# Reordering the opening levels and moving key/value slots behind down products

## What was changed

On ScalarE and TensorE the levels of groups 1 and 2 now follow each other in the opening, before the values of group 0. ScalarE makes the high parts of pieces 10, 11 and 12 only after the four groups, and GpSimd's low parts of pieces 10, 11 and 12 move to slots (2, 0), (2, 1) and (2, 2). In the first tile odd slots are issued on TensorE after the `down` product of their step instead of before it. VectorE's and SyncE's code stays.

```diff
--- before.py
+++ after.py
@@ -863,13 +863,19 @@
                     act.wait_ge(S["s_updated"], BATCH * PAIRS // 2)
                     slot(0, 0, 0)
             low_weight(EARLY - 1)
-            for gr in range(AHEAD):
-                high_weight(0, EARLY + gr)
-                if gr < AHEAD - 1:
-                    slot(0, (gr + 1) // 2, 2 * ((gr + 1) % 2))
-                first_state(gr)
-                slot(0, gr // 2, 2 * (gr % 2) + 1)
-            high_weight(0, EARLY + AHEAD)
+            high_weight(0, EARLY)
+            slot(0, 0, 2)
+            slot(0, 1, 0)
+            high_weight(0, EARLY + 1)
+            for j in range(2):
+                first_state(j)
+                slot(0, 0, 2 * j + 1)
+            slot(0, 1, 2)
+            for j in range(2):
+                first_state(2 + j)
+                slot(0, 1, 2 * j + 1)
+            for k in range(2, AHEAD + 1):
+                high_weight(0, EARLY + k)
             slot(0, 2, 0)
             high_first_x(slice(0, HALF), 2, "x_early")
             high_weight(0, EARLY + AHEAD + 1)
@@ -1035,8 +1041,12 @@
                         else:
                             up(0, v + 1, f + 2 - FC, False)
                         for i, b, s in FIRST_SLOTS.get(v * FC + f, ()):
-                            slot(i, b, s)
+                            if s % 2 == 0:
+                                slot(i, b, s)
                         down(0, v, f, v == 0)
+                        for i, b, s in FIRST_SLOTS.get(v * FC + f, ()):
+                            if s % 2 == 1:
+                                slot(i, b, s)
 
             def ffn(layer, i):
                 if layer == 0 and is_tile(i, 0):
@@ -1058,13 +1068,17 @@
                 split_weight(k)
                 if k == EARLY - 3:
                     slot(0, 0, 0)
+            keys_values(0, 0, 0, 0, kv_early[0], 2)
             slot(0, 0, 2)
-            for gr in range(AHEAD):
-                b, j = gr // 2, gr % 2
-                keys_values(b // 2, gr, b % 2, j, kv_early[j], 2)
-                values(b // 2, gr, b, j)
-                if gr < AHEAD - 2:
-                    slot(0, (gr + 2) // 2, 2 * ((gr + 2) % 2))
+            slot(0, 1, 0)
+            keys_values(0, 1, 0, 1, kv_early[1], 2)
+            values(0, 0, 0, 0)
+            values(0, 1, 0, 1)
+            slot(0, 1, 2)
+            for j in range(2):
+                pe.wait_ge(S["yt_ready"], j + 1)
+                keys_values(0, 2 + j, 1, j, kv_early[j], 2)
+                values(0, 2 + j, 1, j)
             slot(0, 2, 0)
             up(0, 0, 0, True)
             up(0, 0, 1, True)
@@ -1134,7 +1148,7 @@
 
 EARLY = 8
 
-POOL_WEIGHTS = {(1, 0): (8,), (1, 1): (9,), (1, 2): (10,), (2, 0): (11,), (2, 1): (12,), (2, 3): (13,),
+POOL_WEIGHTS = {(1, 0): (8,), (1, 1): (9,), (2, 0): (10,), (2, 1): (11,), (2, 2): (12,), (2, 3): (13,),
                 (3, 0): (14,), (3, 1): (15,)}
 
 FIRST_WEIGHTS = {0: 14, 2: 15}
```

## The computation

```python
# B=4, H=8, S=768, D=48
for t in range(S):
    kt, vt, rt, wt = (k[:, :, t], v[:, :, t], r[:, :, t], w[:, :, t])
    cur = np.einsum('bhd,bhe->bhde', u[None] * kt, vt)
    y[:, :, t] = np.einsum('bhd,bhde->bhe', rt, state + cur)
    state = wt[:, :, :, None] * state + np.einsum('bhd,bhe->bhde', kt, vt)
x = y.transpose(0, 2, 1, 3).reshape(3072, 384)
h = x @ w_in                                 # 384 x 2048
x = np.where(h > 0, h, np.exp(np.minimum(h, 0)) - 1) @ w_out
h = x @ w_in2
out = (h / (1 + np.exp(-h))) @ w_out2
```

## The kernel as it stood

| what | value |
|---|---|
| median of 3 runs | 996.63 us (996.0 to 997.85) |
| profiled execution | 999.8 us, span 998.0 us |
| TensorE busy | 946.7 us, 95% of the span |
| VectorE, ScalarE, GpSimd busy | 560.9, 512.6, 239.4 us |
| granted TensorE clock, 40 to 60 us | 0.50 of full |
| granted TensorE clock, from 70 us on | 1.00 of full |
| TensorE busy, 60 to 70 us | 5.72 of 10 us |
| TensorE busy, 100 to 120 us | 17.14 of 20 us |
| VectorE busy, 100 to 120 us | 18.49 of 20 us |
| TensorE busy, 200 to 250 us | 50.00 of 50 us |
| nat load issued at 40.77 us, to landing | 8.5 us |

### One profiled run, no edit

One profiled execution on the slowest core, in us unless ns is written; L12 is line 12 of the kernel. 1 busy time (PEld: TensorE's weight loads), 2 busy tenths in 40 slices (PEclk: granted clock), 3 DMA queues, 4 the chain that ended last, 5 costly groups with the idle time before them and its releaser, 6 DMA issues.

```text
span 998.0 us, 25154 instructions
## 1 busy us (share of the span) xinstructions
PE 946.7 (95%) x9584; PEld 777.9 (78%) x9584; DVE 560.9 (56%) x1086; ACT 512.6 (51%) x1458; POOL 239.4 (24%) x175
## 2 busy tenths in 40 slices
PE   4658888999999999999999999999999999999998
PEld 2458787877787877777778888888888888888887
DVE  6948977877787777778634334343343433433433
ACT  3767656765666566666665455443242332322322
POOL 7982655142415514150000022420000000000000
PEclk9769999999999999999999999999999999999999
DMA  9653323343342335332102113301010010010000
GB/s 296 195 153 103 105 70 101 103 141 97 83 127 48 100 80 160 96 84 82 21 10 83 63 48 96 114 14 64 1 63 0 0 63 0 28 35 0 33 1 32
DMA packets 66239, 74.60 MB, mean 75 GB/s; under 512 B 31456, under 2 KB 46176, under 8 KB 64736
## 3 DMA queue, kind: packets, MB, share of 16 engines
q1 hardware_dynamic: 54128, 63.72, 21.2%
q10 hardware_dynamic: 12016, 9.53, 3.5%
HBM read 58.29 MB, written 14.94 MB: 73 GB/s over the span
## 4 chain that ended last, share of the span: by engine, by line
PE 90%; issue 2%; DMA 2%; DVE 2%; POOL 1%; ACT 1%; SPq 1%; POOLq 0%; ACTq 0%; DVEq 0%
PE acc_ps L1022 14%; PE h_ps L1003 13%; PE h_ps L1004 13%; PE h_ps L1005 13%; PE acc_ps L1024 13%; PE acc_ps L1023 13%; PE a_ps L922 3%; PE a_ps L971 2%; PE a_ps L976 2%; PE a_ps L935 1%; PE a_ps L949 1%; PE a_ps L932 1%; DMA nat<-nat_dram 1%; DVE rk L554 1%; SPq L247 1%
## 5 line engine op out<-in xcount | busy, mean ns | idle before, releaser
L1003 PE MATMUL h_ps<-x_hi,win_hi 128*128 128x512 f32 (+1 forms) x624 | 234.9, 376 | 9.8 <-DVE x_lo L597 6.4
L1022 PE MATMUL acc_ps<-g_hi,wout_hi 128*128 128x512 f32 (+1 forms) x624 | 241.7, 387 | 0.0
L618 DVE TENSOR_TENSOR g_lo<-h_ps,g_hi 128x512 fp32r<-128x512 f32 (+1 forms) x208 | 134.7, 648 | 189.7 <-ACT g_hi L796 189.4
L796 ACT CAST g_hi<-h_ps 128x512 fp32r<-128x512 f32 (+1 forms) x208 | 115.3, 554 | 234.2 <-PE acc_ps L1024 210.0
L1004 PE MATMUL h_ps<-x_lo,win_hi 128*128 128x512 f32 (+1 forms) x624 | 233.6, 374 | 0.0
L1005 PE MATMUL h_ps<-x_hi,win_lo 128*128 128x512 f32 (+1 forms) x624 | 233.4, 374 | 0.0
L1024 PE MATMUL acc_ps<-g_hi,wout_lo 128*128 128x512 f32 (+1 forms) x624 | 233.3, 374 | 0.0
L1023 PE MATMUL acc_ps<-g_lo,wout_hi 128*128 128x512 f32 (+1 forms) x624 | 232.6, 373 | 0.0
L1003 PEld LDWEIGHTS h_ps<-x_hi,win_hi 128*128 128x128 f32 x624 | 118.5, 190 | 33.3 <-issue 10.7
L1022 PEld LDWEIGHTS acc_ps<-g_hi,wout_hi 128*128 128x128 f32 x624 | 117.3, 188 | 26.7 <-issue 7.1
L1005 PEld LDWEIGHTS h_ps<-x_hi,win_lo 128*128 128x128 f32 x624 | 118.6, 190 | 20.8
(11 more groups left out here) (94 smaller groups left out, 933.0 us busy)
## 6 DMA issues: line engine op xcount, KB each, us to landing
nat<-nat_dram SPq DMA_DIRECT2D x11, 1152.0 KB, 8.2
rk<-dt_dram SPq DMA_DIRECT2D x24, 448.0 KB, 5.4
stage<-wt_dram SPq DMA_DIRECT2D x19, 384.0 KB, 3.2
wb<-dt_dram SPq DMA_DIRECT2D x24, 224.0 KB, 3.8
v_sb<-v_dram SPq DMA_DIRECT2D x24, 192.0 KB, 3.0
a_sb<-coef_dram SPq DMA_DIRECT2D x288, 2.0 KB
z_dram<-ys SPq DMA_DIRECT2D x6, 768.0 KB, 5.0
xn<-z_dram SPq DMA_DIRECT2D x6, 768.0 KB, 5.3
```

What stands on the lines that cost most here:

```text
L618: nc.vector.tensor_tensor(g_lo[:, f % 2, cols], h_ps[f % 2][:, cols], g_hi[:, f % 2, cols].bitcast(F32), ALU.subtract).then_inc(S["g_lo_re ...
L796: nc.scalar.copy(g_hi[:, f % 2, cols], h_ps[f % 2][:, cols]).then_inc(S["g_hi_ready"], 1)
L1003: nc.tensor.matmul(h, win_hi[:, p, c, of], x_hi[:, c, cols], start=(c == 0), stop=False)
L1022: nc.tensor.matmul(acc, wout_hi[:, f // 2, f % 2, of], hi, start=(f == 0), stop=False)
```

## Expected

After the first tile TensorE was taken as busy without a gap, so shifts in the opening and first tile pass to the end nearly whole: 996.6 + 2.2 (opening) - 5.3 (first tile) = 993.5 us, range 989.5 to 998.3.

## Timing with the edit

About level: a run takes 0.31% more time than it did.

| | before | after |
|---|---|---|
| median of 12 runs | 997.0 us (994.75 to 1000.73) | 1000.44 us (996.58 to 1001.22) |
| ratio after / before | | 1.0031, 95% interval 1.0019 to 1.0043 |
| profiled execution | 999.8 us, span 998.0 us | 998.74 us, span 997.0 us |
| first up product at | 63.86 us | 65.45 us |
| granted clock over the span | 0.985 | 0.981 |

The change makes the kernel 0.31% slower, about 3.1 us; 993.5 us was forecast. So single spans aren't compared here, only places inside them.

What follows compares the result with a forecast made beforehand.

Steps and rivals of the forecast that it cites:

- The request for x goes at about 59.6, the first up product at about 66.0.: Opening, SyncE's queue: x waits behind piece 13, which waits for piece 10's low part at 59.1; before, 57.39 and 63.86 us.
- Its first step: Opening, GpSimd: the product of group 2 needs the nat transfer, issued at 40.77, 8.5 us to landing, so 49.3 us.
- 2.2 us later than before.: Opening: the request for x, and the first up product with it, come 2.2 us later, added to the time.
- the 3 us I gave them: Opening: back-to-back levels put the last store of the second batch about 3 us earlier, hidden by the later request for x.
- I count half: 5.3 us gained.: First tile, TensorE: down products fill 10.6 us of waits ahead of keys and values; half counted, as up products wait for low_g.
- The way to the other side: First tile: VectorE and ScalarE pace it, nothing gained, the opening's 2.2 us stay: 998.8 us; no chance of its own given.

## Review

### Why the prediction was wrong

The main cause, outright: the change makes the low part of weight piece 10 late, and SyncE's queue, which issues in order, holds the load of x behind the load of piece 13 that waits for it; and moving the slots gained next to nothing to set against this. With only that piece put back in its early place the kernel took 993.54 us where the whole change took 1000.58 and the kernel before 996.94, and its first up product came at 58.54 us in place of 65.54.

1. **"The request for x goes at about 59.6, the first up product at about 66.0."** It went at 59.43 and 59.52 in the two profiled executions of the change, and the first up product came at 65.45 and 65.54. The path from GpSimd over piece 10 and SyncE's queue to x was right. Its first step was not: GpSimd's product of group 2 did not wait for the transfer of its input (nat), issued at 38.07, but for VectorE's sum, done at 49.07. That both gave a product at about 49.2 was luck. Where VectorE was earlier, with the opening changed alone, GpSimd's product started at 47.60 and x was asked for at 57.86.

2. **"2.2 us later than before."** This term was about right, from a start that no single profile gives. It took 57.39 us from a profiled execution of before that ran 999.8 us against a median of 997.0. With the same opening and only the slots moved, x was asked for at 55.62 and the first up product came at 61.71; in another run with that opening the two were at 57.40 and 63.52. Against these three (63.86, 61.71, 63.52) the change's 65.45 and 65.54 are 1.6 to 3.8 us late, about 2.5 against their mean. In before the request hangs on the stores of x, and these on coefficient transfers that differ between executions (4.7 us for one store in one profile, 3.8 in another); in the change it hangs on the chain over GpSimd, which gave 59.43 and 59.52. And the earlier stores could have brought more than the 3 us I gave them: without the wait for piece 10, x was asked for at 52.04, 3.6 to 5.4 us earlier than with the old opening. The prediction had said that they are hidden, and they were.

3. **"I count half: 5.3 us gained."** This is the step that failed: half of TensorE's 10.6 us of waits ahead of keys and values was counted as gained by putting odd slots (keys, values) behind the down product. The waits ahead of keys and values went from 10.6 us to 0.3 as said, but the waits of up products for `g_lo` went from 3.4 to 10.8 us, where VectorE works without a gap from the state update, which waits for the values, until `g_lo`. With the slots moved alone the kernel took 996.99 us beside 997.66, ratio 0.9990 (0.9975 to 1.0006): about 1 us, not told apart from zero. The first tile itself, from the first up product to the first of 512 columns, took 121.25 us in before and 118.90 with only the opening changed, and 119.93 to 120.98 in four profiles with odd slots behind (the change twice, the slots alone, the change with piece 10 put back): no gain that stands out from the difference of the two executions in the old order. Letting ScalarE and VectorE do their share behind `high_g` and `low_g` too gave only 0.5 us more: waits for `g_lo` of 7.8 us and new ones of 3.0 us for VectorE's doublings and state update. The way to the other side that the prediction named, VectorE and ScalarE pacing the first tile so that only the opening's loss stays (998.8 us), is what happened in kind, with a larger loss. The Trainium skill says in "Perfetto Trace Analysis", section "Tensor Engine Instruction (MATMUL, LD_WEIGHTS)", that VectorE, ScalarE and GpSimd are "strict FIFO". The trace agrees: in the change `g_lo` at 164.39 us stands behind 3.45 us of a slot's work on VectorE, and TensorE idles for the last 2.05 us of it.

4. **A term that was missing.** Idle time of TensorE in few long pieces can be followed by a fall of its clock. In the change's profile a wait of 2.05 us that ended at 164.85 is followed by a granted clock of 0.54 and 0.61 from 166 to 170 us, most of it at the level of 1.2 GHz. All five profiled kernels with odd slots behind the down product, and a repetition of the change, have one to three such stretches after 72 us; the two with odd slots ahead of it have none. It is not the main reason for the change's loss, as with piece 10 put back there are two such stretches and the kernel is faster than before. The price is small: the coefficient products of one slot took 1.95 us there instead of 1.21 and the down product after it about 1.8 us instead of 1.1, so about 1.4 us for this stretch.

What stays open: whether the parts add up. The opening alone measured 1.0001 (0.9989 to 1.0014) and the slots alone 0.9990 (0.9975 to 1.0006), while the whole was 1.0031 and 1.0030, with lower ends of 1.0019 and 1.0016. The upper ends of the two parts together, 1.0020, just reach that, so the scatter may hide a small cost of the opening. The profiles show where executions of the same opening part. VectorE's copy of 112x512 elements at 28 us took 3.79 us in both profiles of the change and 1.05 with the opening alone. With the long copy GpSimd's product waited until 49.13 and x was asked for at 59.43, with the short one at 47.60 and 57.86. With the opening alone the first up product was late even so (65.66), as VectorE's low part of x took 2.68 us, but the first tile then took 2.35 us less than in before: the clock rose to its upper level 3.5 us after the first up product and not 5.8, and a wait of 1.6 us ahead of coefficient products shrank to 0.2. These are single executions; how often each of these happens in either kernel, no run shows.

### What to carry to other kernels

- Before work is put off because an engine has slack elsewhere, follow its semaphore to every queue that waits for it: here a wait for a weight piece stood ahead of a load on the critical path, and with the awaited work put back in its early place the kernel was 7.0 us faster.
- A wait on TensorE that another engine's chain causes may not be gained by moving TensorE's own instructions: count what that chain then ends later. Here 10.3 us of one wait came back as 7.4 us of another.
- Read the time of the place that a change moves from more than one execution where they spread: the start to compare with lay between 61.7 and 63.9 us. And compare the length of the stretch that a change is to shorten, here the first tile, in every profile at hand.

### What the runs showed of the hardware

- TensorE's granted clock fell to 0.5 for 3 to 4 us after idle times of 1.70 to 2.05 us inside an otherwise busy stretch (in the change, in the slots alone and with piece 10 put back), but not after each: 1.97 us, ended at 91.53 in the change's profile, had no dip behind it, and of two waits of 2.05 us one had it (ended at 164.85 in the change) and one not (ended at 162.19 in the slots alone). In before the longest idle time between 68 and 200 us is 1.59 us, and there is none.
- One copy of 112x512 elements on VectorE took 1.04 to 1.05 us in the profiles of before, of the opening alone and of the kernel with odd slots late on all three engines (TensorE, ScalarE, VectorE), and 3.77 to 3.79 us in the other five. Timeline of VectorE, then of GpSimd, in the change:

```profile
27.80 3.79 DVE L550 COPY e<-rk 112x512 f32<-112x512 f32 x1
```

```profile
26.69 1.89 POOL L394 TENSOR_TENSOR prod<-ys,u_nat 128x768 f32<-128x768 f32 x1
28.49 1.04 POOL L399 TENSOR_TENSOR prod<-ys 128x384 f32<-128x384 f32 x1
29.44 1.86 POOL L401 TENSOR_TENSOR prod<-prod,ys 128x768 f32<-128x768 f32 x1
31.38 1.07 POOL L431 TENSOR_TENSOR ys<-ys,g 128x384 f32<-128x384 f32 x1
```

The long copy began 1.1 us into GpSimd's first product and ended at 31.59, 0.3 us after its last. The short copies began 1.1 us into the same product too, so the moment of its start does not tell the two apart. The Trainium skill says in "GPSIMD Engine Reference", section "1. Specifications", that GpSimd shares its interfaces to SBUF with VectorE, and that there is contention with VectorE's instructions "in a 2-port perf mode or with two SBUF inputs". The trace agrees in so far as the long copy lasts about as long as GpSimd's run of products; that the sharing is the cause, and when it bites, no run here shows.
